# The block scans of the second and third slots move from VectorE to GpSimd

### What does this kernel compute?

```python
# q, k, v, a_re, a_im: (4, 8, 768, 48)
mag = np.sqrt(a_re * a_re + a_im * a_im)
scale = np.minimum(mag, 0.999) / (mag + 1e-06)
a_re_n, a_im_n = (a_re * scale, a_im * scale)
for t in range(S):
    new_re = ar * S_re - ai * S_im
    new_im = ar * S_im + ai * S_re
    kv = np.einsum('bhd,bhe->bhde', k[:, :, t], v[:, :, t])
    S_re, S_im = (new_re + kv, new_im)
    y[:, :, t] = np.einsum('bhd,bhde->bhe', q[:, :, t], S_re)
...
# x: y as (3072, 384)
g = x @ w_gate
x = ((g * (1.0 / (1.0 + np.exp(-g)))) * (x @ w_val)) @ w_out        # d_ff 1536
h = np.maximum(np.maximum(x @ w1, x @ w2), x @ w3)                   # d_ff 768
return h @ w_out
```

### Which lines change?

VectorE keeps the scan of the first slot alone. GpSimd, which already does the chains of every slot but the first, now does normalisation and scan for the second and third slots too, right behind their chains, as it does for the later ones. The steps are taken out of VectorE's list; nothing else in the lists moves.

```diff
-LAST_SCANNED_BY_DVE, LAST_ROTATED_BY_DVE = 2, 6
+LAST_ROTATED_BY_DVE = 6
...
 def early_attention(start):
...
-    steps += [(5.2, "d6"), (20.9, "bp"), (21.7, "norm"), *((22.5 + 1.9 * i, ("scan", 2 ** i)) for i in range(6))]
+    steps += [(5.2, "d6"), (20.9, "bp")]
     steps += [(36.0, "pre"), (37.3, "c0"), (37.31, "c1"), (37.32, "c2"), (38.6, "rk"), (38.7, "rq")]
...
             for p in range(1, TOTAL):
                 local_products(p)
-                if p > LAST_SCANNED_BY_DVE:
-                    scans(p)
+                scans(p)
                 if p > LAST_ROTATED_BY_DVE:
                     turns(p)
```

### What does the profiler show before the change?

One profiled execution on the slowest core, in us unless ns is written; L12 is line 12 of the kernel. 1 busy time (PEld: TensorE's weight loads), 2 busy tenths in 40 slices (PEclk: granted clock), 3 DMA queues, 4 the chain that ended last, 5 costly groups with the idle time before them and its releaser, 6 DMA issues.

```text
span 1358.1 us, 28940 instructions
## 1 busy us (share of the span) xinstructions
PE 1239.7 (91%) x12040; PEld 787.0 (58%) x12040; DVE 836.1 (62%) x1237; ACT 544.9 (40%) x1146; POOL 520.1 (38%) x690
## 2 busy tenths in 40 slices
PE   0476789999999999999999999999999999999999
PEld 0365556566565656656565656666565656666555
DVE  7988685675948567664957667664957666341101
ACT  2434543536362354526362354526362352421100
POOL 1505062544435252743636372743636372000000
PEclk9977789999999999999999999999999999999999
DMA  3941100101000201010010201010010100000000
GB/s 83 208 173 27 42 13 30 25 25 39 21 25 2 65 7 43 13 36 27 2 44 2 65 7 42 13 36 27 1 45 1 56 8 1 10 1 19 0 0 18
DMA packets 55522, 44.32 MB, mean 33 GB/s; under 512 B 39904, under 2 KB 45280, under 8 KB 55392
## 3 DMA queue, kind: packets, MB, share of 16 engines
q1 hardware_dynamic: 51936, 37.76, 11.0%
q10 hardware_dynamic: 3456, 4.72, 1.0%
HBM read 37.75 MB, written 7.08 MB: 33 GB/s over the span
## 4 chain that ended last, share of the span: by engine, by line
PE 42%; POOL 14%; ACT 5%; DVE 3%; issue 3%; ACTq 0%; DVEq 0%; POOLq 0%
PE mo L567 13%; PE mo L553 10%; PE mo L560 6%; PE mo L574 6%; POOL bp_tmp L409 4%; POOL bp L412 3%; POOL bp L413 2%; ACT MT L827 2%; PE sc L674 1%; POOL chain_tmp L385 1%; PE sc L651 1%; POOL un L386 1%; POOL bp_tmp L400 1%; PE tr L664 1%; PE tr L694 1%
## 5 line engine op out<-in xcount | busy, mean ns | idle before, releaser
L567 PE MATMUL mo<-x2T,w_sb 128*128 128x384 f32 x864 | 298.9, 494 | 0.0
L567 PEld LDWEIGHTS mo<-x2T,w_sb 128*128 128x128 f32 x864 | 158.0, 190 | 97.8 <-issue 1.2
L553 PE MATMUL mo<-xT,wv_sb 128*128 128x384 f32 x576 | 209.2, 500 | 0.0
L553 PE MATMUL mo<-xT,wg_sb 128*128 128x384 f32 x576 | 203.8, 490 | 0.2 <-DVE xT L1069 0.2
L560 PE MATMUL mo<-h,wo_sb 128*128 128x384 f32 x576 | 200.1, 492 | 0.0
L553 PEld LDWEIGHTS mo<-xT,wg_sb 128*128 128x128 f32 x576 | 108.0, 192 | 69.8 <-issue 1.6
L977 DVE TENSOR_TENSOR QT<-QT,MB 96x768 f32<-96x768 f32 x96 | 113.1, 1178 | 50.3 <-PE sc L645 26.4
L560 PEld LDWEIGHTS mo<-h,wo_sb 128*128 128x128 f32 x576 | 105.4, 191 | 63.3 <-issue 2.5
L553 PEld LDWEIGHTS mo<-xT,wv_sb 128*128 128x128 f32 x576 | 103.3, 191 | 57.2 <-issue 1.1
L967 DVE TENSOR_TENSOR KT<-KT,MB 96x768 f32<-96x768 f32 x96 | 121.1, 1262 | 3.4
L843 ACT COPY MK<-KT 96x768 f32<-96x768 f32 x80 | 73.9, 923 | 117.4 <-DVE KT L967 115.8
(11 more groups left out here) (149 smaller groups left out, 1831.4 us busy)
## 6 DMA issues: line engine op xcount, KB each, us to landing
kn<-in_k_dram SPq DMA_DIRECT2D x16, 288.0 KB, 4.2
qn<-in_q_dram SPq DMA_DIRECT2D x16, 288.0 KB, 4.2
out_dram<-x2T ACTq DMA_DIRECT2D x24, 192.0 KB, 1.9
un<-in_a_re_dram SPq DMA_DIRECT2D x15, 288.0 KB, 3.2
un<-in_a_im_dram SPq DMA_DIRECT2D x15, 288.0 KB, 3.4
w_sb<-in_moe_w_dram SPq DMA_DIRECT2D x3, 1152.0 KB, 13.0
v_turned<-in_v_dram SPq DMA_DIRECT2D x8, 288.0 KB
vc<-in_v_dram SPq DMA_DIRECT2D x32, 72.0 KB, 2.3
```

Of the source, the lines that this page charges most:

```text
L553: last = nc.tensor.matmul(mo[bank][:, 0:TOK], w[:, c, g * P:(g + 1) * P], xT[:, c, :], start=c == 0, stop=c == KM - 1)
L567: last = nc.tensor.matmul(mo[bank][:, 0:TOK], w3_sb[i][:, c, g * P:(g + 1) * P], x2T[:, c, :], start=c == 0, stop=c == KM - 1)
```

### What were the times without the change?

| quantity | value |
|---|---|
| time, median of 3 | 1360.63 us (1359.5 to 1361.07) |
| profiled execution's own time | 1359.9 us |
| its span | 1358.1 us |
| TensorE busy | 1239.7 us (91%) |
| VectorE busy | 836.1 us (62%) |
| ScalarE busy | 544.9 us (40%) |
| GpSimd busy | 520.1 us (38%) |
| mean granted TensorE clock | 0.976 |
| first dense matmul (L553) | at 157.57 us |
| VectorE busy, 70 to 80 us and 80 to 90 us | 9.30 and 8.91 of 10 us |
| GpSimd busy in the same two stretches | 0.00 and 0.00 of 10 us |

### Faster or slower?

Run time went up by 0.61%.

The changed kernel took 1369.61 us (median of 6, 1365.74 to 1371.51) beside 1360.7 us for the kernel before (median of 6): 8.9 us more, ratio 1.0061, 95% interval 1.0049 to 1.0073. The profiled execution is one of the longer ones, 1370.85 us with a span of 1369.1 us, so what follows adds up to 11.0 us of span rather than to 8.9 us.

What follows compares the result with a forecast made beforehand. The prediction took the arrival of the scan's prefix products at TensorE to bound the opening. Products 1.6 us later in each of two slots in series gave 3.2 us more, forecast as 1364.0 us, range 1360.0 to 1367.5 us.

Steps and rivals of the forecast that it cites:

- The path: Slot ends in the opening: set by when TensorE gets the scan's prefix products; time taken from VectorE is mostly off it.
- The scan's size: Second and third slots: GpSimd's scan at 17.14 us brings the products 1.6 us later per slot, 3.2 us in all.
- 1 to 2 us of relief: Late in the scan: an emptier VectorE could stretch GpSimd's instructions less and give 1 to 2 us back.
- The work taken from VectorE: Second and third slots: about nine microseconds per slot leave VectorE; score steps close earlier but wait behind the products' read.
- the sum: Both slots in series: products 1.6 us later in each, 3.2 us in all, forecast 1364.0 us.
- The clock: TensorE's longer wait for the products could leave its clock low for longer, costing about 1 to 2 us.
- the likelier side: Whole kernel: slower by over 0.2% at chance 0.52, within 0.2% at 0.33, faster by over 0.2% at 0.15.

### Why was the prediction wrong?

The main cause of the 8.9 us: GpSimd delivers the prefix products of the block scan later than VectorE did, in two slots in series, and all that TensorE has left in a slot stands behind them. From the block transposes to the read of the products it took 16.53 us before in both slots, and 19.44 and 19.09 us after. Behind the late products TensorE then worked at the low clock for longer, which cost 1.8 and 1.7 us more. With two of the six doublings left out of both scans, so that they ended sooner, the kernel was back at 1360.46 us, ratio 1.0007.

- **The path.** The prediction said that the end of a slot goes by the arrival of the products, that what is taken from VectorE is mostly off the path, and that the loss appears in full at the first dense matmul. This held. TensorE waited 7.36 and 6.67 us for the products with all score work done, and from the first dense matmul to the end it was 1200.5 us before and 1200.6 us after.
- **The scan's size, the first term that was off.** The scan was priced at 17.14 us on GpSimd, and so at 1.6 us more per slot, 3.2 us in all. It took 18.44 and 18.09 us and cost 2.9 and 2.6 us, 5.5 us in all. The 17.14 us were the first and shortest of GpSimd's scans in the trace of the kernel before; the next was 18.14 us, and all others 19.25 to 20.27 us. The cause of the stretch was named rightly: with VectorE held still the same scan took 13.1 us. The prediction also hoped for 1 to 2 us of relief from a VectorE with less to do late in the scan. VectorE's score work went on beside the second slot's scan until 86.82 us, and only in the last 2.6 us, from 87.04 us on, did GpSimd's instructions run again at the durations that they have beside a still VectorE; the scan still came out 1.3 us above the price, not below it. The work taken from VectorE was also said to be about nine microseconds per slot; its instructions of the second slot's scan add up to 7.4 us, but the sum did not use this number.
- **The clock, the second term, and the one that was priced too low.** A longer wait of TensorE was said to cost about 1 to 2 us by a clock that stays low for longer, set against as much relief, so that the sum held nothing for it. From the products to the state update it took 8.34 and 8.45 us before, 10.15 us in both slots of the changed kernel's profile: 3.5 us, with the second slot's state products at 2.13 us in place of 1.19 us. With dummy matmuls in the wait this stretch fell to 6.2 us and the kernel to 1363.43 us, a ratio of 1.0026 in place of 1.0061. So a high clock there gives back 4.8 us, which is more than the 3.5 us that the change added, as some low clock was there before. The profile is of a long execution, 1370.85 us; how much of the median's 8.9 us is the clock's is not shown.
- **What wasn't in the sum.** GpSimd's two chains ahead of the scans, which the change doesn't touch, took 0.7 and 0.4 us longer in the profiled execution. The second slot's chain took 20.65 us before, 21.36 us after and 20.77 to 21.32 us in the profiles of the four experiments; the third slot's took 20.68 us before, 21.07 us after and 20.41 to 20.95 us in the four, so its 0.4 us is within the spread of these profiles. No run isolates the cause.
- **Direction and range.** Slower was named as the likelier side, and the path and both causes of delay were named; their sizes were wrong. The sum, 3.2 us, was little more than a third of the 8.9 us, and the upper end of the range, 1367.5 us, lay 2.1 us too low because the scan was priced by its shortest case, and the clock's cost was netted against a relief that the scan's time does not show. With the second slot's scan moved alone the kernel took 1365.93 us, ratio 1.0045 (1.0030 to 1.0060): the loss splits over the slots, though not cleanly in halves, and 1.8 us of this run's time arise far behind the opening from a cause that is open.

### What carries over to other kernels?

Work moved from a busy engine to an idle one is worth what it takes off the path, and costs what its result comes later. Ask who reads the result, what stands behind that reader in its list, and price the work by the typical case of the same work beside the same neighbour, not by the shortest one. An engine that now waits longer may also work slower afterwards: here 5.5 us of later products came with 3.5 us of slower TensorE work behind them, and dummy matmuls in the wait gave 0.35% of the 0.61% back.

### What did the runs show of the hardware?

VectorE and GpSimd didn't slow each other in proportion; in the rows below they look as if they took turns. Timeline of the kernel after:

```profile
72.96 0.74 POOL L403 TENSOR_TENSOR bp<-bp,bp_tmp 48x264 f32<-48x264 f32 x1
...
73.19 1.33 DVE L977 TENSOR_TENSOR QT<-QT,MB 96x768 f32<-96x768 f32 x1 [3.43 <-PE sc L645]
73.78 1.75 POOL L409 TENSOR_TENSOR bp_tmp<-bp 48x512 f32<-48x512 f32 x1
74.44 1.91 DVE L967 TENSOR_TENSOR KT<-KT,MB 96x768 f32<-96x768 f32 x1
```

Alone, VectorE's instruction takes 0.95 us and GpSimd's of 512 elements 1.15 us. VectorE's first ends at 74.52, 0.82 us behind GpSimd's end at 73.70; GpSimd's next ends at 75.53, 1.01 us behind that; VectorE's next ends at 76.35, 0.82 us behind that. Each is nearly its own full duration behind the other's end, as if it had started only then. The same is seen at 86.00 us, where GpSimd's instruction of 400 elements ends, and 86.82 us, where VectorE's does. The Trainium skill, "SBUF — State Buffer", section "Who interferes with whom", calls the port pair that the two engines share an exclusive lock, and says that a VectorE instruction with two SBUF inputs contends with a GpSimd instruction that reads SBUF. All four instructions above have two inputs in SBUF, and the trace agrees, with 13.1 us for the scan beside a still VectorE and 18.1 to 18.4 us beside a working one.

A wait of 6.67 to 7.36 us on TensorE was followed by 0.50 of the full clock in the next ten-microsecond stretch, in both slots; with dummy matmuls in the same wait of the second slot the clock was 1.00 up to its end and on to 94 us. The Trainium skill, "TensorE: Matmul & The Clock Gate", section "What's actually happening", says that the gate follows how busy the array has been recently; the trace agrees. How long the clock then stayed low differed: 0.50 from 86 to 104 us in the changed kernel, but with the second slot's scan alone on GpSimd, behind 6.23 us of waiting, 0.50 from 86 to 94 us and 1.00 from 96 to 98 us, so that the state products took the full-speed 1.19 us. The kernel before, with no such wait, had 0.50 from 82 to 90 us. What decides when the clock comes back was not tested. That variation may be why the changed kernel's times spread over 5.8 us and those with the dummy matmuls over 2.3 us: the granted clocks of the single executions go with the times, but no run shows which is the cause.
